# Attention on one core: the values product moved from between two groups of turns to behind all of them

## The edit

The values product of a step is issued behind the turn into misc instead of between the turns into pt_a and those into pt_b. Which fifth it takes is unchanged.

```diff
                 for j in range(MID):
                     last = turn_prob(pt_a, j * P, n, j)
                 last.then_inc(pta_done, 1)
-                if t == QT - 1:
-                    values_main(g, 0)
-                elif real(g - 1):
-                    values_main(g - 1, t + 1)
                 pe.wait_ge(prob_done[1], n + 1)
                 if n:
                     pe.wait_ge(ptb_read, n)
@@ -512,6 +508,10 @@
                 if t == QT - 1 and real(g - 1):
                     values_rest(g - 1, misc, REM)
                 turn_prob(misc, 0, n, MID).then_inc(mid_done, 1)
+                if t == QT - 1:
+                    values_main(g, 0)
+                elif real(g - 1):
+                    values_main(g - 1, t + 1)
```

## The program it belongs to

```python
def _attn_ref(q, k, v, w1, b1, w2):            # q, k, v: (4, 8, 576, 64)
    scores = scale * np.matmul(q, k.transpose(0, 1, 3, 2))
    ...                                        # bias (8, 576, 576) from a small MLP of the distances
    scores = scores + bias.transpose(2, 0, 1)[None, :, :, :]
    scores = scores - np.max(scores, axis=-1, keepdims=True)
    attn = np.exp(scores)
    attn = attn / (np.sum(attn, axis=-1, keepdims=True) + 1e-09)
    return np.matmul(attn, v).astype(np.float32)
x = attn_out.transpose(0, 2, 1, 3).reshape(2304, 512)
x = (h - np.tanh(h)) @ w_out                   # h = x @ w_in
out = moe2(x)                                  # 8 experts, one for each token
```

## The kernel as it stood

| | before |
|---|---|
| median of 3 runs | 1053.6 us |
| the profiled execution | 1053.64 us |
| its span | 1051.4 us |
| TensorE (PE) busy | 1014.1 us, 96% |
| VectorE (DVE) busy | 689.2 us, 66% |
| ScalarE (ACT) busy | 631.6 us, 60% |
| scores, L420 | 58.0 us, x320 |
| values of 512 queries, L435 | 85.7 us, x320 |
| exponentials, L574 | 123.6 us, x160 |
| addition of the bias, L657 | 114.1 us, x160 |

### Its profile

How to read it: one execution, slowest core, us unless ns; L and a number is a source line. 1 busy time by engine, 2 the same in 40 slices (tenths; PEclk the granted TensorE clock), 3 DMA queues, 4 the chain that set the end, 5 groups by cost and what they waited for, 6 DMA issues and landing times. The chain is left out here.

```text
span 1051.4 us, 19004 instructions
## 1 busy us (share of the span) xinstructions
PE 1014.1 (96%) x6540; PEld 788.5 (75%) x6540; DVE 689.2 (66%) x1570; ACT 631.6 (60%) x1340; POOL 88.0 (8%) x134
## 2 busy tenths in 40 slices
PE   6889999999999999999999999999999999999995
PEld 2256666666665789988988989888877888888884
DVE  7987878787888897766757657668753442632321
ACT  6987777777777685666556656567732432732421
POOL 0000000000000000000100100101023231331221
PEclk9999999999999999999999999999999999999998
DMA  7772252522412530010000100201115351631111
GB/s 222 257 261 58 62 177 63 168 71 74 142 52 94 183 111 1 31 31 31 18 14 31 31 1 31 81 31 47 51 51 206 121 195 40 214 101 41 36 40 36
DMA packets 62094, 92.15 MB, mean 88 GB/s; under 512 B 24486, under 2 KB 29990, under 8 KB 61990
## 3 DMA queue, kind: packets, MB, share of 16 engines
q1 hardware_dynamic: 56806, 79.32, 22.8%
q0 software_dynamic: 4192, 11.07, 3.2%
q10 hardware_dynamic: 1008, 0.61, 0.2%
HBM read 66.19 MB, written 25.73 MB: 87 GB/s over the span
## 5 line engine op out<-in xcount | busy, mean ns | idle before, releaser
L1009 PE MATMUL score<-dl_xt,dl_weights 128*128 128x384 f32 x1152 | 219.9, 339 | 0.0
L1009 PEld LDWEIGHTS score<-dl_xt,dl_weights 128*128 128x128 f32 x1152 | 202.1, 188 | 8.5 <-issue 3.0
L574 ACT ACTIVATE at_prob<-at_neg,at_negmax 128x576 f32<-128x576 f32 (+1 forms) x160 | 123.6, 773 | 54.1 <-DVE at_negmax L657 40.2
L1169 ACT ACTIVATE dl_val<-score 128x384 f32<-128x384 f32 x96 | 47.1, 490 | 131.1 <-PE score L1009 129.2
L1261 DVE SCALAR_TENSOR_TENSOR dl_sq<-dl_sq,dl_val 128x384 f32<-128x384 f32 x96 | 53.6, 558 | 99.3 <-ACT dl_sq L1171 99.0
L657 DVE CUSTOM_DVE_ANT_0 at_neg<-score,at_bias 128x576 f32<-128x576 f32 (+1 forms) x160 | 114.1, 749 | 2.2 <-PE score L420 1.7
L1816 PE MATMUL o_acc<-dl_weights,ex_ht_hi 128*128 128x512 f32 x336 | 108.9, 405 | 0.8 <-ACT ex_y_sb L1904 0.8
L1786 PE MATMUL score<-dl_weights,ex_xt_hi 128*128 128x512 f32 x336 | 105.7, 396 | 0.0
L435 PE MATMUL o_acc<-at_prob_t,at_v_nat 128*64 128x512 f32 (+1 forms) x320 | 85.7, 616 | 1.2 <-DVE at_o_sb L693 1.2
L428 PEld LDWEIGHTS pt_b<-id_sb,at_prob 128*128 128x128 f32 (+1 forms) x320 | 32.0, 140 | 63.5 <-ACT at_prob L574 48.1
L1479 POOL DMA_INDIRECT slot_dram<-slot_rows,slot_i x18 | 17.8, 989 | 727.1 <-DVE slot_i L1342 723.4
(11 more groups left out here) (222 smaller groups left out, 1987.8 us busy)
## 6 DMA issues: line engine op xcount, KB each, us to landing
dl_raw<-in_moe_w SPq DMA_DIRECT2D x12, 1024.0 KB, 7.0
ex_raw_b<-in_moe_w SPq DMA_DIRECT2D x8, 1024.0 KB, 5.6
at_bias<-bias_dram SPq DMA_DIRECT2D x3, 2304.0 KB, 9.6
bias_dram<-at_prob SPq DMA_DIRECT2D x20, 288.0 KB, 2.1
at_k_all<-in_k SPq DMA_DIRECT2D x16, 288.0 KB, 3.4
at_q_all<-in_q SPq DMA_DIRECT2D x16, 288.0 KB, 4.0
at_v_nat<-in_v SPq DMA_DIRECT2D x16, 288.0 KB, 3.1
bias_dram<-at_rows_sb SPq DMA_DIRECT2D x16, 288.0 KB, 3.7
```

What stands on the lines that cost most here:

```text
L574: nc.scalar.activation(prob[n % 2][0:m, c, :], neg[c][n % 2][0:m, :], ACT.Exp, bias=negmax[c][n % 2][0:m, 0:1], scale=-1.0, accum_out=tota ...
L1009: last = nc.tensor.matmul(h_ps[m % NHB][:, 0:CN], w[f // KT][:, k, fc], x[c % 2][:, k, :], start=k == 0 and n == 0, stop=k == KT - 1 and n ...
```

## Measured

Run time stayed within half a per cent, down by 0.15%.

| | before | changed |
|---|---|---|
| median, 20 runs each | 1053.75 us | 1051.95 us |
| lowest to highest | 1052.44 to 1056.52 | 1051.3 to 1053.16 |
| ratio of the times, with 95% interval | | 0.9985 (0.9979 to 0.9991) |
| the profiled execution, its span | 1053.64, 1051.4 us | 1052.57, 1050.2 us |

The changed kernel is 1.8 us, 0.15%, faster; the forecast was 1055.5 us, slower. The time lies in the range that was given, but on the other side of no change.

A forecast was written before the change was run, and what follows sets the result against it. The prediction took TensorE, without idle time, and an equally long ScalarE and VectorE loop as the bound. Per pair 0.5 us lost and 0.42 won, perhaps 0.15 net loss, made about +2 us on 1053.6: 1055.5 us, range 1047 to 1062.

The forecast's parts named there:

- The cost in the last tile: Last query tile of a pair: values behind the turns delay the next scores 0.6 us, losing about 0.5 us a pair.
- The first step that failed: Source of gain: pt_b turned about a microsecond earlier in a normal step, ending ScalarE's wait, about 0.42 us a pair.
- ScalarE's wait for pt_b: Once in each pair of heads, 5.5 us in 13 times; it goes, giving about 0.42 us a pair.
- the saved change of work on TensorE: One change between kinds of work less per step on TensorE, estimated at 0.1 us but counted as none.
- The second step that failed: Sum per pair: 0.5 us lost, 0.42 won, perhaps 0.15 net loss; times 16 pairs about +2 us.
- a loop of VectorE and ScalarE: In the attention, these engines' loop takes as long as TensorE's step, so the saved 0.1 us counts as none.
- The strongest way to the other side: The saved TensorE change counts in full, 0.1 to 0.15 us in 80 steps: about 1044 us; no separate chance given.

## Review

### Why the prediction was wrong

The main cause of the outcome: in the steady pairs the change wins and loses the same, 17.51 us a pair in both kernels. TensorE's steps get 0.50 us shorter in the first three tiles and 0.50 us longer in the last two. What is left comes from the ends of the attention. In the traces 1.14 us lie between the first turn and the dense layer. The first pair loses 0.30 us, because its full tiles have no values to move and its last tile still pays. The last pair gains: 0.56 us up to its last tile, which no later scores take back, and 0.84 us from there on, most of it because its last values now fill a gap of 0.97 us behind the last turn. The pairs between make up the rest (0.04).

**The cost in the last tile was right, and so was its way.** The prediction said that the pt_b turns would start 0.4 us earlier, the scores 0.6 us later, and the next bias addition about 0.5 us later. Measured from the fourth tile's bias addition, the turns come 0.37 us earlier, the scores 0.84 us later and the bias addition 0.63 us later. In TensorE's steps tiles 4 and 5 grew from 7.30 to 7.80 us. With the values left in place in the last tile only, the kernel took 1049.3 us (ratio 0.9964, interval 0.995 to 0.9977), and a pair 17.18 instead of 17.51. Moved in the last tile only, they cost 1064.17 us.

**The first step that failed is where the gain comes from.** The prediction took as gain ScalarE's wait for pt_b, 0.42 us a pair, and counted the saved change of work on TensorE at nothing. The runs show the reverse. The wait does go from the list, but in the kernel before it did not set the step: in the first two tiles TensorE's rows follow each other without a wait, 3.38 and 3.39 us. With pt_b turned as early as in the changed kernel and the wait for it gone, but TensorE still going back from values to turns, the step was 3.45 us without a wait of TensorE. With the values behind the scores, so that the wait was there again (3.8 us in 13 times), the first two steps were 3.23 and 3.24. What won is TensorE's own time: the first three steps fell from 3.38, 3.39 and 3.44 to 3.24, 3.24 and 3.23 us. That the total, 0.50 us a pair, lies near the 0.42 of the forecast is luck.

**The second step that failed is the sum.** It read "0.5 lost and 0.42 won, perhaps 0.15 us net loss a pair", times 16. The two terms differ by 0.08, not 0.15, which would be about 1.3 us in 16 pairs; the net loss in a steady pair was 0.00. And the last pair was multiplied like the others, although nothing comes behind its last tile that the values could delay, and the trace before has TensorE's idle 0.63 and 0.97 us right there. A net of two terms of half a microsecond, each uncertain by a tenth, times 16, can't give a sign. The chances, 0.41 for slower against 0.35 for faster, nearly said so.

**What a change of array use costs.** It is 0.14 us on TensorE, more than the 0.1 that was estimated. A full tile has one change less (scores, turns, values, scores in place of scores, turns, values, turns, scores), and the first step fell by 0.14. With one turn put into the midst of the small values product, two changes more, the last step grew by 0.28 us. With the two values products put together, one change less, it fell by 0.15. The Trainium skill, page TensorEngine Tiling (Array Packing), section Key Properties, says that a change of tiling mode drains TensorE. The trace agrees with a cost at the change: a turn follows a turn after 0.11 us, and the values or the scores after 0.20, but the scores follow a 64-row turn, in the same form 64\*128, after 0.01. The weight load goes with it: that of a turn behind a turn starts 0.11 us ahead of its product (206.10 for 206.21), that of the first scores together with it (206.52). No run separates the two as causes.

**Why this gain did not come out as time.** The prediction's reason, a loop of VectorE and ScalarE, was right in kind but drawn too small. Read from the timeline, the round that holds a pair of the changed kernel is: bias addition of the second tile, VectorE and ScalarE through the next tiles, the last exponential, the pt_b turns, the small values, the large values, the scores, the bias addition of the next pair. From the bias addition of the third step to that of the fourth it is 3.51 us (225.35 to 228.86), where TensorE needs 3.24, so the second exponential comes late in the fourth and the last tile. Two members of the round were tested. VectorE's two operations of 0.34 us together in the second step, taken out, shortened the changed kernel's pair by 0.26 us, all of it in the fourth tile. Scores put ahead of the values in the last tile started the bias addition 0.8 us earlier and left the pair at 17.51, as the two values products then met in the next step. The rest of the round is argued. With the values ahead of the pt_a turns everywhere, TensorE had the same few changes, but it waited for VectorE before the scores, and the pair took 17.46.

In the kernel before the two operations still took 0.12 us a pair, though TensorE was 99.75% busy. There the scores of the third and fourth tile's steps start 0.24 and 0.32 us behind the turn into misc instead of 0.20: short waits for VectorE that the busy share does not show.

**The strongest way to the other side** was given as 1044 us, if the saved change counted in full in all 80 steps. It did not in this order. A mixed order came to the same time: with the values behind the turns in the first three tiles only, and in the last tile the small values directly behind the large ones, the kernel took 1043.23 us (ratio 0.9902, interval 0.9885 to 0.9918) and TensorE was busy for 210.00 of 210 us. It is not the rival's way in full, as the fourth tile keeps its changes and still fell from 3.38 to 3.30 us.

What stays open: the 0.18 us that pairs 2 to 14 lose together, most of it in two pairs, why the step grew to 3.45 us with the values between pt_b and misc, and how much of the 1.8 us of the medians is the 1.14 us of the one pair of traces. The two profiled executions themselves are 1.07 us apart, which fits the 1.14. With the values moved in the last pair's last tile alone, the timing (0.9994, interval 0.9986 to 1.0003) can't tell its 0.66 us in the trace from nothing.

### What to carry to other kernels

A move of work within an in-order queue is judged tile by tile: the same move wins where nothing has to be waited for and loses where the work was the filling of a wait, and here each was half a microsecond a pair. Apply it where it wins and leave it where it loses: moved in three tiles of five, with the two values products of the last tile joined, the kernel took 1043.23 us, against 1051.95 with all moved; about 3 us of that came with the joining. And treat the first and the last round of a loop apart, since what is delayed at the end may be nothing.

A wait that disappears from the list is not yet the gain. The wait for pt_b went in the kernel with the 3.45 us step as well; what the engine that sets the step does between two starts decides.

### What the runs showed of the hardware

- A change of TensorE between 128\*128, 128\*64 and 64\*128 use cost 0.14 us in three counts: one less in each full tile (0.14), one less in the last (0.15), two more (0.28). By an estimate from the 0.14 the 80 steps make about 11 us of each such change.
- A TensorE at 99.75% busy was not the only limit: work of 0.34 us taken from VectorE shortened its pair by 0.12 us. Its waits before the scores, 0.04 and 0.12 us a pair, show only in the distance of the starts.
